# q and k of the next head pair prepared one to two steps sooner, GpSimd's split of k released by k alone, and the expert choice of the first half of the blocks taken ahead

### What does this kernel compute?

```python
# attention: B, H, S, D = 4, 8, 576, 64
cum = np.cumsum(np.log(np.clip(f, 0.0001, 1.0)), axis=-1)
scores = q @ k.transpose(0, 1, 3, 2) / 8 + cum[:, :, :, None] - cum[:, :, None, :]   # causal, else -1e9
attn = np.exp(scores - scores.max(-1, keepdims=True))
x = (attn / attn.sum(-1, keepdims=True)) @ v          # then (2304 tokens, 512)
# mixture: 8 experts, 512 -> 1024 -> 512
logits = normalized(x) @ normalized(expert_emb).T / tau
e = argmax(logits, axis=1); gate = softmax(logits)[e]
x = gate * (relu(x @ w1[e]) @ w2[e])
# last layer: 512 -> 768 -> 512
out = maximum(maximum(x @ w1b, x @ w2b), x @ w3b) @ w_out
```

### Which lines change?

- VectorE and ScalarE: `k_high` and `q_low` of the first head of the next pair move from steps 3 and 4 to step 2, `q_low` of the second head from step 7 to step 6; `split_q` moves from steps 3 and 6 to steps 2 and 5, ahead of the copy of that step; `finish` of the previous pair moves from step 2 to step 3. At the start `k_high(0, 1)` and `q_low(0, 1)` come after the preparation of the embedding.
- GpSimd: `split_k` no longer waits for `q_ready` (q's low part), only for `k_hi_done`; the `ven_copy` of both heads follow after both splits; half pieces of the first expert's weights are split during the last five pairs, the rest after them, where before all four pieces were split after the last pair.
- SyncE: stores of x and the loads of the first expert's pieces are issued after `next_qk(i + 2, 1)` instead of ahead of the pair's loads, and the pieces are loaded in pairs 9 to 12 instead of 13 and 14, one in each.
- The choice: `first_greatest` takes a range of blocks. The sums of logits are made between the last pairs and in step 5 of the last one, the choice for blocks 0 to 8 in the last step of the last pair, that for 9 to 17 after the last value product; the last pair's x is scaled after it (`finish_logits`, `finish_x`).

```diff
@@ -359,7 +360,22 @@
                 sp.wait_ge(vT_loaded, i * 16)
                 load_vT(sp, i, slot)
 
-            def pair(i, r, qk=True, vT=True):
+            def later_work(n):
+
+                if n < 3:
+                    sp.wait_ge(x_done, NP)
+                    store_blocks(sp, 3 * n, 3 * n + 3, 0, DM)
...
+                if 1 <= n <= d.QW:
+                    load_expert(sp, d, 0, 0, n - 1)
+
+            def pair(i, r, qk=True, vT=True, between=None):
 
                 sp.wait_ge(scores_done, i * STEPS + (T + 1))
                 load_cum(sp, i * 2 + 2, 0)
@@ -373,6 +389,8 @@
                 load_v(sp, i * 2 + 2, 0)
                 if qk:
                     next_qk(i + 2, 1)
+                if between is not None:
+                    later_work(between)
                 sp.wait_ge(pv_done, i * STEPS + STEPS)
                 load_v(sp, i * 2 + 3, 1)
 
@@ -385,22 +403,9 @@
                     pair(i * 2 + r, r)
             half = NP // 2
             for i in range(half, NP - 1):
-                if i < half + 3:
-                    sp.wait_ge(x_done, NP)
-                    store_blocks(sp, 3 * (i - half), 3 * (i - half) + 3, 0, DM)
...
-                if i >= half + 5:
-                    for n in range(2):
-                        load_expert(sp, d, 0, 0, 2 * (i - half - 5) + n)
-                pair(i, i % 2, qk=i + 2 < NP, vT=i + 3 < NP)
+                pair(i, i % 2, qk=i + 2 < NP, vT=i + 3 < NP, between=i - half)
             for q in range(d.QW):
-                sp.wait_ge(first_split, q + 1)
+                sp.wait_ge(first_split, 2 * q + 2)
                 load_expert(sp, d, 0, 1, q)
             sp.wait_ge(x_done, NH)
             for n in range(3):
@@ -439,12 +444,24 @@
                 hold(pool, pool_passed)
                 nc.gpsimd.tensor_copy(v_sb[:, p, :, D:D + E], ven[:, :, p, :]).then_inc(ven_copied, 1)
 
-            def pair(i):
+            def split_half(n):
+
+                high, low = expert_piece(d, 0, 0, n // 2)
+                at = slice(n % 2 * (d.PW // 2), (n % 2 + 1) * (d.PW // 2))
+                pool.wait_ge(d.raw_loaded[n // 2], 16)
+                nc.gpsimd.tensor_copy(high[:, at], d.raw[:, n // 2, at]).then_inc(first_high, 1)
+                pool.wait_ge(first_high, n + 1)
+                nc.gpsimd.tensor_tensor(low[:, at], d.raw[:, n // 2, at], high[:, at].bitcast(F32), ALU.subtract
+                                        ).then_inc(first_split, 1)
+
+            def pair(i, half=None):
 
                 for p in range(2):
-                    pool.wait_ge(q_ready, i * 2 + (p + 1))
                     split_k(i * 2 + p, p)
                     copy_q(i * 2 + p, p)
+                    if p == 0 and half is not None:
+                        split_half(half)
+                for p in range(2):
                     ven_copy(i, p)
 
             split_k(0, 0)
@@ -475,16 +492,13 @@
             nc.gpsimd.affine_select(out=d.before[:, :], in_=d.ones[:, :], compare_op=ALU.is_gt, fill=0.0, base=0,
                                     pattern=[[1, P]], channel_multiplier=-1).then_inc(const_ready, 1)
             pool.wait_ge(const_ready, 7)
-            with pool.Fori(2, NP) as i:
+            with pool.Fori(2, NP - 5) as i:
                 pair(i)
-
-            for q in range(d.QW):
-                high, low = expert_piece(d, 0, 0, q)
-                pool.wait_ge(d.raw_loaded[q], 16)
-                nc.gpsimd.tensor_copy(high, d.raw[:, q, :]).then_inc(first_high, 1)
-                pool.wait_ge(first_high, q + 1)
-                nc.gpsimd.tensor_tensor(low, d.raw[:, q, :], high.bitcast(F32), ALU.subtract).then_inc(first_split, 1)
-            pool.wait_ge(first_split, d.QW)
+            for i in range(NP - 5, NP):
+                pair(i, i - (NP - 5))
+            for n in range(5, 2 * d.QW):
+                split_half(n)
+            pool.wait_ge(first_split, 2 * d.QW)
             pool.sem_inc(d.pieces_high, d.QW)
             pool.sem_inc(d.pieces_split, d.QW)
 
@@ -541,29 +555,48 @@
                 nc.vector.reciprocal(rsum[:, p, 0:n], rsum[:, p, 0:n]).then_inc(sums, 1)
                 dve.wait_ge(sums, i * 4 + (2 * p + 2))
 
+            def finish_logits(i):
+
+                s, h = i // HB, i % HB
+                dve.wait_ge(pv_done, i * STEPS + STEPS)
+                scale_sums(i, 1, FULL + 2)
+                o = slots(psO[:, 1, 0:(FULL + 2) * W])
+                for a in range(2):
+                    rows = slice(a * TAIL, (a + 1) * TAIL)
+                    nc.vector.tensor_scalar(d.parts[rows, ds(s * BS + 2 * FULL, 1), ds(h, 1), :
+                                                    ].rearrange("p a b e -> p (a b e)"), o[rows, a, D:D + E],
+                                            rsum[rows, 1, a:a + 1], None, ALU.mult)
+                return nc.vector.tensor_tensor(
+                    d.parts[:, ds(s * BS + FULL, FULL), ds(h, 1), :].rearrange("p n a e -> p n (a e)"),
+                    o[:, 2:FULL + 2, D:D + E], rsum[:, 1, 2:FULL + 2].unsqueeze(2).to_broadcast([P, FULL, E]), ALU.mult)
+
+            def finish_x(i):
+                s, h = i // HB, i % HB
+                o = slots(psO[:, 1, 0:(FULL + 2) * W])
+                for a in range(2):
+                    rows = slice(a * TAIL, (a + 1) * TAIL)
+                    nc.vector.tensor_scalar(d.xall[rows, ds(s * BS + 2 * FULL, 1), ds(h * D, D)
+                                                   ].rearrange("p a c -> p (a c)"), o[rows, a, 0:D],
+                                            rsum[rows, 1, a:a + 1], None, ALU.mult)
+                nc.vector.tensor_tensor(d.xall[:, ds(s * BS + FULL, FULL), ds(h * D, D)], o[:, 2:FULL + 2, 0:D],
+                                        rsum[:, 1, 2:FULL + 2].unsqueeze(2).to_broadcast([P, FULL, D]), ALU.mult
+                                        ).then_inc(x_done, 1)
+
             def finish(i, p):
 
-                first, n = (0, FULL) if p == 0 else (2, FULL + 2)
+                if p == 1:
+                    finish_logits(i)
+                    finish_x(i)
+                    return
                 s, h = i // HB, i % HB
-                dve.wait_ge(pv_done, i * STEPS + (FULL if p == 0 else STEPS))
-                scale_sums(i, p, n)
-                o = slots(psO[:, p, 0:n * W])
-                blocks = ds(s * BS + p * FULL, FULL)
-                nc.vector.tensor_tensor(d.xall[:, blocks, ds(h * D, D)], o[:, first:n, 0:D],
-                                        rsum[:, p, first:n].unsqueeze(2).to_broadcast([P, FULL, D]), ALU.mult)
-                if p == 1:
-                    for a in range(2):
-                        rows = slice(a * TAIL, (a + 1) * TAIL)
-                        nc.vector.tensor_scalar(d.xall[rows, ds(s * BS + 2 * FULL, 1), ds(h * D, D)
-                                                       ].rearrange("p a c -> p (a c)"), o[rows, a, 0:D],
-                                                rsum[rows, 1, a:a + 1], None, ALU.mult)
-                        nc.vector.tensor_scalar(d.parts[rows, ds(s * BS + 2 * FULL, 1), ds(h, 1), :
-                                                        ].rearrange("p a b e -> p (a b e)"), o[rows, a, D:D + E],
-                                                rsum[rows, 1, a:a + 1], None, ALU.mult)
-                nc.vector.tensor_tensor(d.parts[:, blocks, ds(h, 1), :].rearrange("p n a e -> p n (a e)"),
-                                        o[:, first:n, D:D + E],
-                                        rsum[:, p, first:n].unsqueeze(2).to_broadcast([P, FULL, E]), ALU.mult
-                                        ).then_inc(x_done, 1)
 
             def copy(i, r, n):
                 b, bank = buffer_of(n), turn_bank(r, n)
@@ -592,16 +625,21 @@
                         row_min(i + 1, 1 - r, n + 2 - STEPS)
                     if n in by_dve:
                         copy(i, r, n)
-                    if n == 2 and not first:
-                        finish(i - 1, 1)
                     if n == T + 1 and not last:
                         keep_ven(i + 1, turn_bank(r, n))
-                    if n in (3, 6) and not last:
+                    if n in (2, 6) and not last:
                         k_high(i + 1, n // 6)
-                    if n in (4, 7) and not last:
-                        q_low(i + 1, n // 7)
+                        q_low(i + 1, n // 6)
+                    if n == 3 and not first:
+                        finish(i - 1, 1)
                     if n == 6:
                         finish(i, 0)
+                    if n == 5 and last:
+                        dve.wait_ge(x_done, NH - 2)
+                        sum_logits(nc, d, BS, 2 * BS, HB - 1).then_inc(logits_summed, 1)
+                        dve.wait_ge(logits_summed, 2)
+                    if n == STEPS - 1 and last:
+                        first_greatest(nc, d, dve, 0, BS, route_chain[0])
 
             nc.vector.memset(zeros[:, :], 0.0).then_inc(zeros_ready, 1)
```

(86 more changed lines are left out.)

### What does the profiler show before the change?

The page is one execution under the profiler, slowest core; times in us unless marked ns, Lnnn a source line. Parts: engine busy times, 40 slices in busy tenths (PEclk is TensorE's granted clock), DMA queues, the critical chain, the costliest instruction groups (busy, mean ns, idle before and its releaser), DMA issues.

```text
span 922.2 us, 16604 instructions
## 1 busy us (share of the span) xinstructions
PE 850.1 (92%) x4964; PEld 769.1 (83%) x4965; DVE 426.5 (46%) x924; ACT 350.9 (38%) x678; POOL 265.0 (29%) x261
## 2 busy tenths in 40 slices
PE   3989898989763999999999999989999999999997
PEld 3988888888762788888888888779999999999996
DVE  6667676766579672652888300035231221212120
ACT  3655555655464434334444343324221211211111
POOL 3322323232163564554555533421010010000000
PEclk9999999999995999999999999999999999999999
DMA  7553546556534653634666410135001010000001
GB/s 181 145 146 95 136 99 168 168 132 176 141 94 160 218 170 119 212 113 138 219 209 216 128 45 34 46 93 169 24 25 34 23 35 35 1 36 1 35 1 35
DMA packets 53126, 98.15 MB, mean 106 GB/s; under 512 B 23705, under 2 KB 27161, under 8 KB 53089
## 3 DMA queue, kind: packets, MB, share of 16 engines
q1 hardware_dynamic: 46048, 79.83, 29.7%
q0 software_dynamic: 3440, 11.27, 4.2%
q10 hardware_dynamic: 3600, 6.56, 1.9%
HBM read 79.67 MB, written 17.97 MB: 106 GB/s over the span
## 4 chain that ended last, share of the span: by engine, by line
PE 69%; DVE 3%; DMA 1%; issue 1%; ACT 1%; SPq 0%; ACTq 0%; DVEq 0%
PE m_psH L1369 15%; PE m_psY L1369 15%; PE o_psU L1617 8%; PE o_psU L1619 8%; PE o_psU L1618 8%; PE o_psD L1617 3%; PE o_psD L1618 3%; PE o_psD L1619 3%; PE m_psT L1396 2%; PE m_psX L1359 1%; DMA kl<-cum_dram 1%; PE o_psX L1610 1%; PE psO L822 1%; PE psO L827 1%; DVE row_hot L1058 0%
## 5 line engine op out<-in xcount | busy, mean ns | idle before, releaser
L1369 PE MATMUL m_psH<-wexp,m_x_high 128*128 x400 | 103.8, 402 | 1.0 <-ACT m_x_high L1306 1.0
L1369 PE MATMUL m_psY<-wexp,m_h_high 128*128 x400 | 97.9, 397 | 1.2 <-ACT m_h_high L1317 1.2
L1617 PE MATMUL o_psU<-x_high,wb_high 128*128 128x384 f32 x288 | 97.5, 339 | 0.0
L1619 PE MATMUL o_psU<-x_high,wb_low 128*128 128x384 f32 x288 | 96.3, 334 | 0.0
L1618 PE MATMUL o_psU<-x_low,wb_high 128*128 128x384 f32 x288 | 96.2, 334 | 0.0
L1265 POOL TENSOR_TENSOR m_h_low<-hT,m_h_high 128x512 fp32r<-128x512 f32 x48 | 75.3, 1591 | 71.6 <-ACT hT L1318 71.6
L917 DVE TENSOR_TENSOR wexp<-raw,wexp 128x1024 fp32r<-128x1024 f32 x60 | 93.7, 1565 | 1.9
L1369 PEld LDWEIGHTS m_psH<-wexp,m_x_high 128*128 128x128 f32 x400 | 74.3, 191 | 16.7 <-issue 1.6
L1208 DVE CAST wexp<-raw 128x1024 fp32r<-128x1024 f32 x56 | 53.8, 961 | 71.6 <-PE m_psY L1369 70.9
L1369 PEld LDWEIGHTS m_psY<-wexp,m_h_high 128*128 128x128 f32 x400 | 73.4, 188 | 16.1 <-issue 1.4
L679 ACT ACTIVATE prob<-negs,rowmin 128x128 f32<-128x128 f32 (+2 forms) x144 | 82.0, 579 | 11.9 <-DVE rowmin L533 11.9
(11 more groups left out here) (190 smaller groups left out, 1773.5 us busy)
## 6 DMA issues: line engine op xcount, KB each, us to landing
raw<-in_w SPq DMA_DIRECT2D x64, 512.0 KB, 4.8
qk_raw<-in_qk SPq DMA_DIRECT2D x64, 288.0 KB, 4.2
ys_dram<-y ACTq DMA_DIRECT2D x25, 256.0 KB, 2.0
vT_sb<-in_vT SPq DMA_DIRECT2D x16, 288.0 KB, 4.4
raw<-in_wf SPq DMA_DIRECT2D x6, 768.0 KB, 4.2
v_sb<-in_v SPq DMA_DIRECT2D x32, 128.0 KB, 2.6
out_rows_dram<-out_rows SPq DMA_DIRECT2D x16, 256.0 KB, 2.0
x_dram<-xall SPq DMA_DIRECT2D x3, 768.0 KB, 3.7
```

Of the source, the lines that this page charges most:

```text
L1369: return nc.tensor.matmul(out, rows[:, c, :], cols, start=start, stop=stop)
L1617: nc.tensor.matmul(out, ah, bh, start=(c == 0), stop=False)
L1619: last = nc.tensor.matmul(out, al, bh, start=False, stop=(c == len(pairs) - 1))
```

### How fast was the old version?

| | |
|---|---|
| median of 3 runs | 926.04 us (924.84 to 927.17) |
| profiled execution: its own time | 924.07 us |
| its span | 922.2 us |
| PE (TensorE) busy | 850.1 us, 92% |
| DVE (VectorE) busy | 426.5 us, 46% |
| ACT (ScalarE) busy | 350.9 us, 38% |
| POOL (GpSimd) busy | 265.0 us, 29% |
| granted TensorE clock, mean | 0.983 |

### Faster or slower?

Run time went down by 3.2%.

| | before | after |
|---|---|---|
| median | 926.61 us | 896.09 us (894.62 to 900.92, 4 runs) |
| ratio after to before | | 0.9681, 95% interval 0.9639 to 0.9724 |
| span of the profiled execution | 922.2 us | 899.2 us |
| TensorE busy | 850.1 us, 92% | 852.0 us, 95% |
| mean granted TensorE clock | 0.983 | 0.975 |

The kernel became 30.5 us faster by the medians; 906 us had been forecast. The profiled execution of after is its longest of four. Behind 282 us, where only the experts and the last layer are left, it has a granted clock of 0.99 instead of 1.00 and takes 5.0 us more for the same work (617.2 against 612.2 us), so the two traces are compared up to there.

The account below looks back on a forecast made before the run. The prediction took TensorE, 0.8 to 0.9 busy in attention, and its waits as what the change acts on: 926 - 13 (`qa`) - 4 (decay rows) - 4 (choice) + 1 (start) = 906 us, range 897 to 916, 8 times in 10.

Parts of the forecast that it names:

- the wait for the copy of q: Attention, before the tail scores: TensorE's 14.9 us in 13 waits for `qa` shrink by some 13 us.
- the term for the start: Start of the kernel: later `k_high(0, 1)` costs perhaps 1 us.
- the term for the expert choice: End of attention: logit sums leave the end, the chain works on half the blocks, `rank` shrinks: about -4 us.
- The decay rows: Late attention, loads into `kl`: SyncE issues stores and weight loads behind them, so 5.7 us of waits shrink by about 4.
- The way to the other side: Steps 2 and 3: row minimum of step 6 some 1.5 us later, 15 pairs lose; about 930 us; slower: 0.04.
- VectorE did stall for ScalarE's part of q: Step 2 of the pairs: some stalls of VectorE, which now waits for ScalarE's q; no separate size given.

### Why was the prediction right in its direction and too small in its size?

The prediction was 906 us with a range of 897 to 916; the change brought 896.1 (894.6 to 900.9), about 1 us below the low end. That the wait for the copy of q would go, and that it would be the largest part, was right. The largest miss is the size of that term; the term for the start had the wrong sign, and of the term for the expert choice only the part that concerns GpSimd held.

- **The main cause.** Before, GpSimd split k only when VectorE had made q's low part, though it doesn't read it, and TensorE waited for the copy of q (`qa`) that GpSimd made next. With that one wait taken out of the kernel before, and nothing else changed, it took 905.04 us, 0.9774 of before: 21 of the 30 us.
- **Its size was put too low: 13 us forecast, some 20 measured.** The forecast took the 14.9 us that the profile names as a wait for `qa`, and cut them, since the tail scores also wait for row minima. It was the other way round. Another 4.3 us stood in the profile as waits for row minima and 1.0 us as "issue", and they were for `qa` as well: in all 25 places `qa` ends 0.21 to 0.44 us before TensorE starts, the row minimum that is named isn't one that these scores need (the needed one ended 1.9 us and more before, in the two places shown), and all of these waits went with GpSimd's wait. 14.9 + 4.3 + 1.0 = 20.2 us.
- **The moved steps added nothing to it.** Alone on the kernel before they also removed the wait, and took 909.83 us; put back in the kernel after, with GpSimd free of its wait, they left 894.15 us against 896.09. The forecast didn't separate the two parts; either suffices to take the wait away.
- **The start: +1 us forecast, -1.7 measured in the trace.** The forecast saw that k and q of the second head are prepared later, and not who had been held up by them. In the kernel before TensorE waited 1.66 us for the scaled embedding, which VectorE made behind them; after, it starts those transposes at 13.89 instead of 15.55 us and has no wait there. No run isolated this.
- **The decay rows and the choice: -4 and -4 forecast, 6 us together measured.** Moving SyncE's stores and loads and GpSimd's splits of weights alone gave 919.65 us, 0.9935 of before, so 6 us. This holds both the late waits for `kl`, 5.7 us down to 1.0, and 2.2 us of the wait for the choice (6.2 to 4.0). The forecast's guess that the `rank` operation of 2.15 us was held up by GpSimd's splitting was right: with the splits gone it took 0.31 us. The earlier choice itself is worth nothing: with the choice put back behind the last pair the kernel took 895.03 us. In the trace its wait is 1.3 us shorter, but the last x is scaled behind it, and the sums that were moved ahead hold up the last pair's copy by 0.6 us. What the term brought in the end was GpSimd's 2.2 us, not the smaller amount of work.
- **What the slow `rank` shows.** It started 0.38 us into a GpSimd split of 2.35 us and ended 0.17 us after it. Its two inputs are both in SBUF. This agrees with the Trainium skill, "SBUF — State Buffer", section "SBUF: two separate sides": VectorE and GpSimd share a pair of ports as an exclusive lock, for which an operation of VectorE with two inputs in SBUF contends with one of GpSimd that reads SBUF, and the one that starts first holds it to its end.
- **The way to the other side didn't come.** It was that later row minima would make TensorE wait in each pair. After, TensorE was 49.5 of 50 us busy from 60 to 110 us, and its only wait for a row minimum took 0.5 us, at 28 us. VectorE did stall for ScalarE's part of q, as forecast, 15 times for 7.3 us in all, at no cost to TensorE there. The moved `finish` did cost something where nobody had looked: on SyncE's queue. With the steps moved but SyncE's order as before, the late waits for `kl` were 11.8 us instead of 5.7.
- **The parts don't add up, and that is why the order matters.** Putting the old order of SyncE's stores and loads and of GpSimd's splits of weights back into the kernel after cost 22 us (917.84 us), though it gave only 6 us on the kernel before. The faster pace alone doesn't make the decay rows later: with GpSimd's wait alone taken out TensorE's late waits for them were 5.8 us, against 5.7 before. With `finish` a step later they were 11.8 us in the kernel before, and 14.2 us in the kernel after with the old order. Those 14.2 us and the 2.8 us by which the wait for the choice grew (2.9 to 5.7) are 17 of the 22 us. Behind the longest wait, 6.68 us, TensorE ran at a granted clock of 0.51 for 6 us; how much of the other 5 us that is was not separated. Taken in the other order, 21 us for GpSimd's wait and 6 us for the order, both measured on the kernel before, and 1.7 us at the start from the trace make 28.7 of the 30.5 us; the interval of the ratio is 4 us to either side, so nothing more can be read from the rest.
- **What the change brought that is not wanted.** The new order puts a store of half of x and a piece of weights ahead of a load of v, which then lands 7.9 us after its issue, and TensorE waits for that v once, 2.9 us in the trace of after (1.2 us with the steps put back, 1.7 us with the choice put back). Behind it the granted clock was 0.50 for 4 us, so it costs more than the 2.9 us.

### What carries over to other kernels?

Give a wait in a helper engine's program only what its operation reads: the one wait too many, on an engine that was 29% busy, cost 21 us. When a profile names several small waits of one engine for different releasers, look in the timeline which prerequisite of the program ended a constant time before each start; if it is always the same one, add them up. Then check in the program whether the releaser that is named is waited for at all. A queue that issues loads in order should not wait for a late result (here the store of x) ahead of loads that the next step needs: making that result one step later raised the waits behind it from 5.7 to 11.8 us.

### What did the runs show of the hardware?

When VectorE's `q_low`, whose two inputs are both in SBUF, and GpSimd's split of k ran side by side, the later one was held up by almost the whole rest of the earlier one. The split takes 1.42 us alone and 2.00 us in the pair shown of after, where `q_low` had started 0.05 us earlier. Where the split starts first, `q_low` takes 1.75 instead of 0.76 us, as in the kernel with GpSimd's wait alone taken out:

```profile
120.91 1.42 POOL L425 TENSOR_TENSOR kl<-qk_raw,kh 64x576 fp32r<-64x576 f32 x1 [2.35 <-DVE kh L508]
121.19 1.75 DVE L513 SCALAR_TENSOR_TENSOR qs<-qk_raw,qs 64x576 fp32r<-64x576 f32 x1
```

The split ends at 122.33 and `q_low` at 122.94, 0.61 us behind, where it takes 0.76 us alone. By the exclusive lock that the Trainium skill describes in "SBUF — State Buffer", section "SBUF: two separate sides", the second one should wait for the first's end. The trace agrees but for 0.13 to 0.15 us, by which the three operations shown here (this `q_low`, the split of 2.00 us and the slow `rank`) end sooner than that. VectorE's row minima, which read scores from PSUM, were not slowed beside the same split: 0.56 and 0.69 us in the kernel before, at 125.78 and 126.25, against 0.56 and 0.68 us in after, at 111.58 and 112.55, where GpSimd did nothing beside them. From 13 us to the end of attention VectorE was busy for 183.2 us in the kernel with GpSimd's wait alone taken out and for 163.6 before, and TensorE shows no wait for it.
